# Two products of zeros instead of three ahead of the first tile of each expert stage

**Trace summary.** The page is one execution under the profiler, slowest core; times in us unless marked ns, Lnnn a source line. Parts: engine busy times, 40 slices in busy tenths (PEclk is TensorE's granted clock), DMA queues, the critical chain, the costliest instruction groups (busy, mean ns, idle before and its releaser), DMA issues.

```text
span 691.4 us, 13694 instructions
## 1 busy us (share of the span) xinstructions
PE 637.6 (92%) x3754; PEld 526.7 (76%) x3755; DVE 355.5 (51%) x631; ACT 297.7 (43%) x459; POOL 198.1 (29%) x293
## 2 busy tenths in 40 slices
PE   3999499999999999837999999999999999999994
PEld 2887278888888888624788888888888888888883
DVE  5897776656556466467614445244254444522121
ACT  3545746546456555245525344253262534422120
POOL 2000022122212212002243353433434445442432
PEclk9999799999999999977999999999999999999998
DMA  7976799575666652732724537255244551121110
GB/s 267 374 277 202 270 345 347 177 254 173 203 227 202 215 192 60 280 129 54 256 75 142 192 122 248 67 159 186 74 163 170 172 199 59 61 69 51 46 61 19
DMA packets 39148, 118.27 MB, mean 171 GB/s; under 512 B 9583, under 2 KB 9583, under 8 KB 37591
## 3 DMA queue, kind: packets, MB, share of 16 engines
q1 hardware_dynamic: 26774, 89.51, 38.2%
q0 software_dynamic: 10688, 28.18, 12.1%
q10 hardware_dynamic: 1666, 0.32, 0.2%
HBM read 103.40 MB, written 18.41 MB: 176 GB/s over the span
## 4 chain that ended last, share of the span: by engine, by line
PE 87%; DVE 4%; DMA 3%; ACT 2%; issue 2%; POOL 0%; ACTq 0%; SPq 0%; POOLq 0%; DVEq 0%
PE bank L833 12%; PE bank L835 12%; PE bank L834 12%; PE bank L854 11%; PE bank L856 11%; PE bank L855 11%; PE bank L843 6%; PE bank L824 3%; PE bank L717 2%; PE bank L710 2%; PE bank L697 2%; PE bank L959 1%; PE bank L743 1%; DMA x_all<-x_d 1%; ACT W L582 1%
## 5 line engine op out<-in xcount | busy, mean ns | idle before, releaser
L833 PE MATMUL bank<-W,xTh 128*128 (+1 forms) x360 | 148.9, 414 | 2.8 <-DVE xTl L1202 2.8
L854 PE MATMUL bank<-W,hTh 128*128 (+1 forms) x360 | 140.7, 391 | 1.7 <-DVE yrow L1218 0.8
L835 PE MATMUL bank<-W,xTl 128*128 (+1 forms) x360 | 141.1, 392 | 0.0
L834 PE MATMUL bank<-W,xTh 128*128 (+1 forms) x360 | 140.6, 390 | 0.0
L856 PE MATMUL bank<-W,hTl 128*128 (+1 forms) x360 | 140.4, 390 | 0.0
L855 PE MATMUL bank<-W,hTh 128*128 (+1 forms) x360 | 140.1, 389 | 0.0
L572 ACT ACTIVATE hrow<-bank 128x512 f32<-128x512 f32 x90 | 53.7, 597 | 148.1 <-PE bank L835 148.1
L576 ACT CAST hTh<-bank 128x512 fp32r<-128x512 f32 x90 | 52.9, 587 | 149.1 <-PE bank L843 149.1
L1208 DVE TENSOR_TENSOR hTl<-bank,hTh 128x512 fp32r<-128x512 f32 x90 | 62.0, 689 | 94.6 <-ACT hTh L576 94.5
L1202 DVE TENSOR_TENSOR xTl<-bank,xTh 128x512 fp32r<-128x512 f32 x47 | 32.5, 692 | 117.1 <-ACT xTh L568 117.1
L854 PEld LDWEIGHTS bank<-W,hTh 128*128 128x128 f32 x360 | 67.6, 188 | 17.7 <-issue 3.7
(11 more groups left out here) (181 smaller groups left out, 643.8 us busy)
## 6 DMA issues: line engine op xcount, KB each, us to landing
raw<-moe_w_dram SPq DMA_DIRECT2D x64, 512.0 KB, 6.3
x_all<-moe_w_dram SPq DMA_DIRECT2D x64, 512.0 KB, 5.8
qkv<-att_in_dram SPq DMA_DIRECT2D x12, 1024.0 KB, 7.1
x_d<-x_all SPq DMA_DIRECT2D x12, 256.0 KB, 6.7
out_dram<-zeros SPq DMA_DIRECT2D x1, 3072.0 KB, 14.1
x_all<-x_d SPq DMA_DIRECT2D x12, 256.0 KB, 5.0
xrow<-x_d,picked_ids POOLq DMA_INDIRECT x45, 4.0
gate_row<-gates_d,picked_gate POOLq DMA_INDIRECT x29
```

The costliest lines, as they stand in the source:

```text
L833: pe.matmul(h_ps[half][:, :], xTh[:, k, :], hi, start=(k == 0), stop=False)
L834: pe.matmul(h_ps[half][:, :], xTh[:, k, :], lo, start=False, stop=False)
L835: last = pe.matmul(h_ps[half][:, :], xTl[:, k, :], hi, start=False, stop=(k == KD - 1))
L854: pe.matmul(y_ps[:, :], hTh[:, k, :], hi, start=(k == 0), stop=False)
```

**Timings so far.**

| | us |
|---|---|
| median of 3 runs | 693.35 |
| lowest and highest run | 692.27, 694.44 |
| profiled execution, its own time | 693.18 |
| profiled execution, span of the trace | 691.4 |

**Computes.**

```python
def reference(**kwargs):
    attn_out = _attn_ref(**attn_kwargs)             # q, k, v: 2 x 8 heads x 768 x 64
    x = attn_out.transpose(0, 2, 1, 3).reshape(1536, 512)
    x = _moe_ref(x=x, **moe_kwargs)                 # 8 experts, best one
    return _moe2_ref(x=x, **moe2_kwargs)            # 8 experts, best two

# the core of both mixtures, for each expert e:
#   idx, gate = the routing's choice, from logits of x
    h = np.maximum(x[mask] @ w1[e], 0.0)            # 512 -> 1024
    out[mask] += gate[mask, None] * (h @ w2[e])     # 1024 -> 512
```

**Patch.** Each of the two calls of `keep_warm`, one behind each routing's inversion, issues two products of zeros in place of three. Nothing else is changed, and the result does not depend on these products.

```diff
             count(0)
             invert(0)
-            keep_warm(3)
+            keep_warm(2)
             last_tile = stage(0)
...
             count(1)
             invert(1)
-            keep_warm(3)
+            keep_warm(2)
             stage(1)
```

**Forecast.** The prediction took TensorE's chain of waits through the zero products to the first turning as the bound. An earlier turning (-0.6 us) and the first routing's low clock (+2.6 us) summed to +2.0 us: 695.3 us, range 692.4 to 697.8.

**Outcome.** About level: a run takes 0.4% more time than it did.

The change makes the kernel slightly slower: 696.01 us (median of 18 runs, 693.43 to 701.16) against 693.92 us (18 runs, 691.54 to 695.51), a ratio of 1.004 with a 95% interval of 1.0024 to 1.0055. In a second, later comparison it was 1.0041 (1.0029 to 1.0053). The profiled execution took 695.9 us, with a span of 694.2 us.

A forecast was written before the change was run, and what follows sets the result against it.

The forecast's parts named there:

- The removed product hides little: At both routings, the first tile's turning starts only some 0.2 to 0.4 us earlier; both routings together: -0.6 us.
- the slow turning: In the first routing, turning the first tile's rows at the low clock costs 0.3 us more.
- A low clock under the first tile costs about 2.3 us and is not taken up later: First routing: TensorE has hardly a gap, so half speed costs about 2.3 us, with nothing later to absorb it.
- The first routing loses, the second keeps its clock: First routing's clock stays low under the first tile, second's rises as before; the loss is 2.6 us, all in the first.
- The gap between the filler's end and the turning: TensorE's pause after four passes of zero products: 1.2 us before the rows land in the first routing, 0.5 us in the second.
- The clock stays low until the tile's own products have run for some time: First routing: the clock rises only after the first tile's own products have run some 4.5 us.
- Both low: 697.7 us: Case in which the clock stays low in both routings under the first tile's products: about 697.7 us.
- The rival: From the experiments, without a chance: shifted waits and transfers, or parts elsewhere in the kernel, make the loss, not the clock.

**Why the prediction was right, and where it was off.**

The forecast was 695.3 us, slower by 2.0 us; the medians differ by 2.1 us (696.01 against 693.92 us). The main cause is TensorE's clock. With one product of zeros (filler) fewer, the first tile's own products with the weights often run at a granted clock of 0.50 (1.2 GHz), 0.43 us each in place of 0.23 us, and TensorE's work has little slack to take that up. In the traces, all four routings with three filler products had the clock at 1.00 under those products; of the seven with two products and nothing behind the turning (the product that transposes the gathered rows), five had it at 0.50 for a time. Put the third product back into the wait behind the turning, with only two ahead of it, and the loss is gone (693.42 us against 693.02 us before). With one product in each routing the loss more than doubles (698.87 us).

That the sum came within 0.1 us is in part luck. It put the whole loss into the first routing. With two products there alone and three in the second, the kernel took 697.39 us, 4.4 us more than the kernel before beside it, about twice what the forecast gave that routing (2.3 us); and in both traces of the change as made it was the second stage that lost the most.

- *The removed product hides little.* Right. In the kernel before, the rows landed only some 0.6 us ahead of the filler's end, so without the third product the first product with the weights came only 0.46 us and 0.31 us earlier in the profiled execution, where 0.2 to 0.4 us each was said. With the change in the first routing alone, whose turning ran at the low clock, even that was gone: 7.17 us behind the end of the inversion against 7.09 us before. The forecast had it so, with 0.3 us for the slow turning.
- *A low clock under the first tile costs about 2.3 us and is not taken up later.* Right in size where it happens: with the change in the first routing alone, the stretch from the first product with the weights to the next turning grew from 4.26 to 6.59 us, by 2.33 us. Missed was a knock-on. The gather of the third tile, issued the same 1.71 us behind that turning as before, took 9.58 us to land in place of 7.4 us, and TensorE waited 1.28 us for it; the stage became 3.22 us longer. In the three executions whose first tile ran mostly at the low clock this gather took 8.8 to 9.6 us, in the five others 7.4 to 8.4 us. Why a later gather takes longer was not tested.
- *The first routing loses, the second keeps its clock.* Borne out by the times of the two halves: two products in the first routing alone gave 697.39 us (ratio 1.0063), in the second alone 693.29 us (1.0001). Not borne out by the traces of the change as made: in both, the second stage's clock rose as forecast but fell back under or ahead of the first tile's products, and the stage was 2.43 us and 2.04 us longer. The gap between the filler's end and the turning, on which the forecast rested, fits only in part. In the second routing the clock held with a gap of 0.30 us and fell back with 0.40, 0.46 and 1.22 us. In the first, gaps of 0.97, 0.98 and 1.06 us went with a clock that rose and held, one that rose and fell back, and one that stayed low. The gap was not varied by itself.
- *The clock stays low until the tile's own products have run for some time.* Too simple. In one profiled execution of the change it rose at 85.1 us, in the gap, and stayed up in the first stage, which was then 0.55 us shorter, no more than a stage moves by itself (one with its filler left as before came out 0.63 us longer, another 0.93 us shorter); in another it rose near 84.1 us and fell back at 87.5 us, under the products; with the change in the first routing alone it stayed low past 92.4 us. The Trainium skill, "TensorE: Matmul & The Clock Gate", Part 1, says that the same kernel has different numbers of products at the low clock from run to run; the traces agree, with none at 0.43 us under the first tile of the first stage in one execution of the change and seven in another. This would explain why its times spread over 7.7 us, where the kernel before spread over 4.0 us; that it does is not shown. It does make one trace a poor guide to which stage loses.
- *Both low: 697.7 us.* The terms of the forecast add up to 697.9 us for that case. With one product in each routing, where both stages began at the low clock, the kernel took 698.87 us.

The rival, that shifted waits and transfers make the loss without the clock, does not carry it: the time returns when only the wait behind the turning is filled, with one more product whose result nothing reads. And TensorE waited over 0.3 us for a gather behind the first tile's only in executions whose first tile ran mostly at the low clock.

Open stays how much each routing adds in the change as made. Its two traces put most of the loss into the second stage, and with the wait behind the first stage's turning filled alone a ratio of 1.0016 (1.0002 to 1.0030) was left. But two products in the second routing alone cost nothing (0.9990 to 1.0013), and two in the first alone cost a ratio of 1.0063 (1.0043 to 1.0083), more than both together (1.0040, 1.0024 to 1.0055), though the intervals overlap. As measured, the halves do not add up to the whole. The executions at 698 to 701 us, four of 18, would fit a loss in both stages, and none of them was profiled.

**What to carry to other kernels.**

Filler work that is to hold the clock does so safely only where it reaches up to the moment when the real work can begin, or where the short wait right behind that is filled as well; where it ended 0.4 to 1.2 us ahead of the turning, the clock was low under the real products in five of six traced cases. Judge filler by the granted clock under the first real products and by the landing time of their data, not by its own cost on the chain of waits. Filler that hides behind a transfer gives back only the part that ends after the data lands, here 0.3 to 0.5 us of the some 1.7 us of a product. As the clock's course differs from execution to execution, decide by many timed runs and use single traces only to see the mechanism.

**What the runs showed of the hardware that was not expected.**

- The clock can fall back soon after it rose, with no idle stretch over 1.4 us: it rose near 320.6 us, TensorE worked 1.74 us of the 3.60 us to 324.2 us, and the granted clock was 0.52 from there to 327.6 us, under the tile's products.
- It can rise while TensorE is idle: at 85.1 us the filler had ended 0.7 us before, and the turning had not begun.
- The same gather of one tile's rows (the third tile of the first stage) took 7.4 us from issue to landing in one execution and 9.58 us in another, in which it was issued 3.0 us later; the DMA engines moved 398 GB/s and 379 GB/s meanwhile. At 9.58 us it became the end of a wait of TensorE, 1.28 us long.
